# Adding up the partial row lists one digit later, in a kernel of attention and two expert layers

**Trace summary.** The page is one execution under the profiler, slowest core; times in us unless marked ns, Lnnn a source line. Parts: engine busy times, 40 slices in busy tenths (PEclk is TensorE's granted clock), DMA queues, the critical chain, the costliest instruction groups (busy, mean ns, idle before and its releaser), DMA issues.

```text
span 1482.2 us, 29239 instructions
## 1 busy us (share of the span) xinstructions
PE 1265.5 (85%) x10275; PEld 1017.0 (69%) x10275; DVE 974.9 (66%) x2672; ACT 521.6 (35%) x1146; POOL 386.0 (26%) x418
## 2 busy tenths in 40 slices
PE   7795897439899999999999724879999999999997
PEld 6683795338687888888888613556667585767676
DVE  5689536867666667766655577867787868773222
ACT  4545214413344444444443301313233323323443
POOL 5414324631111111111111102122232231423331
PEclk9997658869999999999999955979999999998999
DMA  8694735242445544654511002112031212132110
GB/s 291 226 389 174 297 119 207 102 132 88 156 158 185 184 160 161 198 194 150 178 34 48 24 6 87 72 30 95 27 107 34 96 44 86 51 98 87 42 48 25
DMA packets 59705, 181.19 MB, mean 122 GB/s; under 512 B 8656, under 2 KB 22864, under 8 KB 56496
## 3 DMA queue, kind: packets, MB, share of 16 engines
q1 hardware_dynamic: 41328, 136.72, 26.7%
q0 software_dynamic: 11472, 31.24, 6.5%
q10 hardware_dynamic: 6768, 11.36, 2.1%
HBM read 128.38 MB, written 50.91 MB: 121 GB/s over the span
## 4 chain that ended last, share of the span: by engine, by line
PE 48%; DVE 17%; issue 8%; ACT 3%; POOL 2%; DMA 1%; ACTq 0%; POOLq 0%; SPq 0%; DVEq 0%
PE bank L942 12%; PE bank L860 11%; PE bank L881 10%; PE bank L924 8%; PE bank L956 3%; DVE W L1768 2%; DVE arena L1566 2%; DVE arena L1743 2%; PE bank L966 1%; DVE arena L1524 1%; DVE arena L1245 1%; PE bank L847 1%; PE bank L909 1%; ACT arena L1132 1%; POOL arena L1952 1%
## 5 line engine op out<-in xcount | busy, mean ns | idle before, releaser
L860 PE MATMUL bank<-arena,W 128*128 128x256 f16 (+1 forms) x2256 | 248.8, 270 | 29.3 <-DVE arena L1492 29.3
L860 PEld LDWEIGHTS bank<-arena,W 128*128 x2256 | 211.0, 100 | 63.7 <-issue 34.4
L881 PE MATMUL bank<-W,arena 128*128 x2064 | 239.7, 276 | 0.0
L942 PE MATMUL bank<-W 128*128 128x256 f16 (+1 forms) x1920 | 236.1, 281 | 2.5 <-DVE W L1768 2.5
L924 PE MATMUL bank<-W 128*128 128x512 f16 (+1 forms) x1152 | 223.6, 347 | 1.7 <-DVE W L1768 1.2
L881 PEld LDWEIGHTS bank<-W,arena 128*128 128x128 f16 x2064 | 201.3, 98 | 29.9
L942 PEld LDWEIGHTS bank<-W 128*128 128x128 f16 (+1 forms) x1920 | 189.3, 104 | 26.0 <-DVE W L1768 2.7
L1768 DVE SCALAR_TENSOR_TENSOR W<-bank,W 128x512 f16<-128x512 f32 (+1 forms) x192 | 110.7, 592 | 115.4 <-ACT W L1168 115.0
L1524 DVE SCALAR_TENSOR_TENSOR arena<-bank,arena 128x512 f16<-128x512 f32 (+1 forms) x188 | 116.2, 640 | 101.6 <-ACT arena L1103 101.5
L1976 POOL DMA_INDIRECT out<-arena,W x80 | 84.1, 1051 | 324.5 <-ACT arena L1177 309.8
L924 PEld LDWEIGHTS bank<-W 128*128 128x128 f16 x1152 | 108.5, 99 | 81.8 <-issue 6.6
(11 more groups left out here) (280 smaller groups left out, 1611.4 us busy)
## 6 DMA issues: line engine op xcount, KB each, us to landing
arena<-w SPq DMA_DIRECT2D x64, 512.0 KB, 4.4
w_halves<-arena SPq DMA_DIRECT2D x32, 512.0 KB, 5.2
W<-w_halves SPq DMA_DIRECT2D x8, 2048.0 KB, 9.0
W<-w SPq DMA_DIRECT2D x6, 2048.0 KB, 11.9
arena<-rows_by_expert SPq DMA_DIRECT2D x39, 258.0 KB, 4.1
rows_mixed<-arena ACTq DMA_DIRECT2D x39, 258.0 KB, 4.1
arena<-vT SPq DMA_DIRECT2D x9, 1024.0 KB, 6.3
W<-q SPq DMA_DIRECT2D x14, 640.0 KB, 4.4
```

The lines of the kernel that those rows point to most:

```text
L860: m = e.matmul(bank[c // 2][:, (c % 2) * 2 * P:(c % 2) * 2 * P + n], expert_w(i, wl * KC * FF + k_ * FF + c * P, P), x16[:, (xl * KC + k_) ...
L881: m = e.matmul(y_bank(i, t)[:, 0:CE], h[:, a:a + P], expert_w(i, W2H + (2 * c + wl) * CE, CE), start=(c == 0 and wl == 0 and hl == 0), sto ...
L942: m = e.matmul(yb[0:rows, 0:C], h2[:, a:a + rows], wb[:, 2 * HW + (2 * c + wl) * C:2 * HW + (2 * c + wl + 1) * C], start=(c == 0 and hl == ...
```

**Timings so far.**

| | before |
|---|---|
| profiled execution | 1483.88 us |
| its span | 1482.2 us |
| mean granted TensorE clock | 0.907 of full speed |
| PE busy | 1265.5 us (85%) |
| DVE busy | 974.9 us (66%) |
| ACT busy | 521.6 us (35%) |
| POOL busy | 386.0 us (26%) |
| chain that ended last | PE 48%, DVE 17%, issue 8%, ACT 3% |

**Reference program.**

```python
def _moe2_ref(x, w_gate, w1, w2):
    N, D = x.shape
    E = w_gate.shape[1]
    cap = N // E
    logits = x @ w_gate
    order = np.argsort(-logits.flatten())
    assigned = -np.ones(N, dtype=np.int64)
    counts = np.zeros(E, dtype=np.int64)
    for idx in order:
        tok, e = int(idx) // E, int(idx) % E
        if assigned[tok] >= 0 or counts[e] >= cap:
            continue
        assigned[tok] = e
        counts[e] += 1
        ...
    for e in range(E):
        mask = assigned == e
        h = np.maximum(x[mask] @ w1[e], 0.0)
        out[mask] = h @ w2[e]
```

**Modification.** The sum of the partial lists ("rows") stands one digit later, at digit 3 of the phase and not at digit 2. It does so twice: in the list from which the order of all engines is made, and in the count that the operation waits for on the chip, since the counts are written to the same PSUM bank that the sum reads. The partial lists themselves ("inv") stay at digits 1, 2 and 2. Phase 1, whose lists are made before its first digit, and the last two lists, made after all phases, are not touched.

```diff
             routing += [("above", "DVE", 1.75, (ph, d_)), ("count", "PE", 0.4, (ph, d_))]
-            if ph and not early and d_ == LIST_AT[ph][-1]:
+            if ph and not early and d_ == LIST_AT[ph][-1] + 1:
                 routing.append(("rows", "DVE", 0.4, (ph - 1,)))
...
             if k + 1 < PHASES and LIST_AT[k + 1][-1]:
 
-                e.wait_ge(s_count, at(k + 1, LIST_AT[k + 1][-1]))
+                e.wait_ge(s_count, at(k + 1, LIST_AT[k + 1][-1] + 1))
             e.wait_ge(s_dve, own.n)
```

**Outcome.** Change in run time: +0.63%.

The changed kernel took 1488.68 us, the median of 7 runs (1486.3 to 1490.64), against 1481.35 us before: 1.0063 times as long, 95% interval 1.004 to 1.0086. It is slower by about 7 us, inside the range that was given. The median lies just past the bound of 0.5%; the interval reaches to both sides of it.

A forecast was written before the change was run, and what follows sets the result against it. It took TensorE as nearly full, with the routing chain seeming to pace the phases. Between 1 to 4 us in all and +6 to +12 us it chose +4.5 us, predicting 1486 us, range 1475 to 1499.

The forecast's parts named there:

- two sums: Cost of the later gather in all: 1 to 4 us if the routing fills the gap, +6 to +12 us if five phases each pay.
- the larger chance, 0.45: Chance given to a time within 0.5% of the kernel before; faster by over 0.5% had 0.17, slower 0.38.
- an extra of over 1 us: On GpSimd, a store now going in front of the gather would delay it by over 1 us more.
- The slack: Fourth gather's data lands at about 1142.9 us, TensorE's transpose takes it at 1144.81: 1.9 us spare against a 3.2 us delay.
- the mitigation: Routing seems to pace the phases; expert work shifts against it once, routing fills the gap: 1 to 4 us in all.
- the per-phase sum: TensorE at the transposes loses 1.3 to 2.5 us in each of five phases: +6 to +12 us.
- The rival: Rebuilt order of turns, VectorE's expert operations and digits blocks less: 1.5 to 2 us less per phase, about 1472 us; faster by over 0.5%: 0.17.

**Why the prediction was right.**

**The main cause.** VectorE sums the list of an expert's rows, GpSimd gathers those rows from HBM by it, and TensorE transposes them, each in an order that is fixed when the kernel is built. With the sum one digit later the rows are gathered too late for TensorE's fixed order. Its transposes waited 10.0 us for gathered rows instead of 3.9, and TensorE's idle time in the second layer grew by 7.4 us with its work unchanged at 540 us; the kernel became about 7 us slower (1488.68 against 1481.35 us). Summing the lists one digit later in VectorE's program alone, every other engine's order as before, made 1490.9 us, with 14.3 us of these waits. With the list early and GpSimd's order as before, but TensorE's order still that of the changed kernel, the time was 1480.68 us, with 1.0 us of them; the kernel before, timed beside both, took 1480.45 us.

**The forecast** of 1486 us was a value between two sums: 1 to 4 us in all if the routing fills the gap, 6 to 12 us if each of five phases pays 1.3 to 2.5 us (which is 6.5 to 12.5 us). The measured 7 us belong to the second. That the time lies in the range of 1475 to 1499 us says little, since that holds for either sum; and the larger chance, 0.45, stood on a change within 0.5%, where the median is 0.63%. In the changed kernel four phases pay, not five: the earliest waited 3.3 us before and after.

**Two things hold the gather, not one.** The orders are rebuilt from the moved sum, which also puts one more store in front of the gather in three phases. With the list early but the store in front, the kernel took 1488.68 us; with the store behind but the list late, 1487.51 us. Either one is enough to make the gather late, so undoing one gains nothing that the timing resolves. The prediction named the store as an extra of over 1 us; it added next to nothing, since it ended within 0.2 us of the list (1211.88 and 1211.75 us in one phase), and the gather started 0.81 us after the list with the store in front as without it.

**Waiting is not the whole price.** With TensorE's rebuilt order and the list early, the kernel with the store in front took 8 us more than the one with the store behind, but its transposes waited only 4.3 us longer. In one phase of their traces 2.84 us are lost: 0.94 us by that wait, and 1.90 us because TensorE was busy longer with as many instructions, at a mean granted clock of 0.98 against 1.00. The clock stood at the lower of its two levels from about 1190.5 to 1193.7 us, and twelve matmuls took 4.40 us instead of 2.75; until 1188.48 us TensorE had sat idle for 1.26 us, as it had for 1.27 us at the same place in the other kernel, where the clock did not fall. This lies 24 us ahead of the phase's wait for rows, so that wait did not bring it. Whether the late gathers of earlier phases do is not shown; the kernel before has a phase at 0.98 too, without a wait for rows.

**The slack was read rightly.** The prediction took the gather as 3.2 us later against a slack of 1.9 us, so 1.3 us of waiting per phase. With only the list late, the first gather of one phase goes out 7.50 us before the transposes, which waited 1.86 us; before it went out 9.10 us ahead and they did not wait. So the slack was 1.60 us, and the gather came 3.46 us later. Where the prediction was short is the start of the gather: it let it go out as soon as the list was done, and that took 0.81 us (1207.83 to 1208.64).

**The step that failed** is the mitigation: that the routing paces the phases and fills the gap, so that the shift is paid only once, 1 to 4 us in all. The changed kernel waits in every phase, 0.9 to 2.24 us in four of them that had 0.5 us together. TensorE, busy 66.07 of the 69.80 us of a phase before, had little idle time to give. While it stands at the transposes, the routing's next small matmul stands behind them in its order: VectorE had its counts ready at 1219.62 us and got that matmul's result only at 1222.09, after 2.46 us of idle time where it had 0.53 us before. The routing stood still with TensorE, the distance between phases grew from 69.9 to between 72 and 74 us, and no head start was gained. The low end of the per-phase sum, +6 us, was the better forecast; going below it to +4.5 us was not earned.

**The rival** was that the rebuilt order blocks less and saves 1.5 to 2 us a phase. TensorE's rebuilt order with the early list and GpSimd's old order took 1.0007 times the kernel before, interval 0.9983 to 1.003: no gain that the timing shows. It does block less in one place: with the late list the transposes of the earliest phase waited 7.1 us in the old order and 3.3 us in the rebuilt one.

With the list early and the store still in front, GpSimd stood idle for 2.53 us at the store whose data was not there, and the gather behind it, whose list was ready, went out 5.27 us after that list. This agrees with the Trainium skill: "DMA: Bandwidth & Descriptors", section "Anatomy of one DMA — SWDGE (gpsimd) path", says that DMA engines do not wait on semaphores, and that the wait happens on the issuing sequencer before dispatch.

**What to carry to other kernels.**

A producer that is off the critical path still has a deadline: measure the distance from it through the transfer to the consumer (here 7.5 us from the first gather to the transposes) and compare it with the slack before moving it. Where engines work in a fixed order, a late transfer stops everything that stands behind its consumer, so do not count on other work to fill the gap. Undo each suspect alone and both together: two waits that end at the same moment hide each other. And where the waits do not add up to the loss, compare the busy time of the same instructions and the granted clock, phase by phase.

**What was not expected of the hardware.**

The four gathers of a group are issued one after the other, 1.3 to 1.9 us apart, and the last is there 2.76 us after its start: 7.3 us from the first issue to the data in one phase of the changed kernel (1212.56 to 1219.88 us). The model that makes the order counts 4 times 1.05 us and 2.5 us for this, 6.7 us, so it takes the rows to be there 0.6 us too early; what that costs was not measured.

The chain rows for the data's arrival in that phase:

```profile
1217.12 2.76 DMA W<-rows_mixed,row_of
1219.88 0.25 issue
```
